# Soft mixture after the experts: a maximum of its own for each late tile row, rescaled products, tiles in six groups of four

**Profile.** How to read it: one execution, slowest core, us unless ns; L and a number is a source line. 1 busy time by engine, 2 the same in 40 slices (tenths; PEclk the granted TensorE clock), 3 DMA queues, 4 the chain that set the end, 5 groups by cost and what they waited for, 6 DMA issues and landing times.

```text
span 1015.0 us, 18111 instructions
## 1 busy us (share of the span) xinstructions
PE 998.0 (98%) x7080; PEld 947.1 (93%) x7080; DVE 357.0 (35%) x777; ACT 288.6 (28%) x610; POOL 123.5 (12%) x147
## 2 busy tenths in 40 slices
PE   8999999999999999999999999999999999999995
PEld 6899999999999999999999999999999999999843
DVE  6665646556543222222222222222222222222333
ACT  6543443343423311111123111111331222222323
POOL 3541221122101400000023000000330000000000
PEclk9999999999999999999999999999999999999998
DMA  9753333432303110000003000000030005011785
GB/s 188 188 105 67 71 73 67 91 67 59 78 13 137 72 54 1 0 0 0 1 1 121 2 0 0 0 0 0 0 125 2 1 1 187 0 62 64 248 312 187
DMA packets 131187, 67.06 MB, mean 66 GB/s; under 512 B 106928, under 2 KB 126896, under 8 KB 131120
## 3 DMA queue, kind: packets, MB, share of 16 engines
q1 hardware_dynamic: 126480, 63.87, 22.9%
q10 hardware_dynamic: 4640, 2.31, 0.8%
HBM read 56.72 MB, written 4.72 MB: 61 GB/s over the span
## 4 chain that ended last, share of the span: by engine, by line
PE 94%; DVE 2%; SPq 2%; DMA 1%; ACT 1%; issue 0%; DVEq 0%; ACTq 0%
PE ph L1703 14%; PE po L1722 13%; PE po L1724 13%; PE po L1723 13%; PE ph L1705 13%; PE ph L1704 13%; PE pair L1651 2%; PE pc L1679 2%; PE pc L1685 1%; PE pair L1661 1%; PE ph L1939 1%; PE po L1954 1%; PE pair L1633 1%; PE pair L1637 1%; PE pair L1785 1%; SPq L750 1%
## 5 line engine op out<-in xcount | busy, mean ns | idle before, releaser
L1312 DVE SCALAR_TENSOR_TENSOR h_lo<-ph,h_hi 128x384 fp32r<-128x384 f32 x256 | 142.7, 558 | 503.2 <-ACT h_hi L1034 502.0
L1034 ACT ACTIVATE h_hi<-ph 128x384 fp32r<-128x384 f32 x256 | 126.0, 492 | 508.4 <-PE ph L1705 508.3
L1703 PE MATMUL ph<-xT,w_hi 128*128 128x384 f32 (+1 forms) x768 | 263.6, 343 | 0.4 <-DVE xT L1293 0.4
L1722 PE MATMUL po<-w_hi,h_hi 128*128 128x384 f32 x768 | 259.9, 338 | 0.1
L1705 PE MATMUL ph<-xT,w_lo 128*128 128x384 f32 (+1 forms) x768 | 257.1, 335 | 0.0
L1724 PE MATMUL po<-w_hi,h_lo 128*128 128x384 f32 x768 | 257.0, 335 | 0.0
L1704 PE MATMUL ph<-xT,w_hi 128*128 128x384 f32 (+1 forms) x768 | 257.0, 335 | 0.0
L1723 PE MATMUL po<-w_lo,h_hi 128*128 128x384 f32 x768 | 256.8, 334 | 0.0
L1703 PEld LDWEIGHTS ph<-xT,w_hi 128*128 128x128 f32 x768 | 144.2, 188 | 6.0 <-issue 4.8
L1722 PEld LDWEIGHTS po<-w_hi,h_hi 128*128 128x128 f32 x768 | 144.2, 188 | 2.3 <-issue 1.5
L1704 PEld LDWEIGHTS ph<-xT,w_hi 128*128 128x128 f32 x768 | 144.4, 188 | 0.0
(11 more groups left out here) (296 smaller groups left out, 754.3 us busy)
## 6 DMA issues: line engine op xcount, KB each, us to landing
v<-in_moe_w_dram SPq DMA_DIRECT2D x12, 1536.0 KB, 9.8
raw<-in_moe_w_dram SPq DMA_DIRECT2D x6, 1536.0 KB, 8.6
q_in<-in_q_dram SPq DMA_DIRECT2D x48, 96.0 KB, 2.6
v_in<-in_v_dram SPq DMA_DIRECT2D x48, 96.0 KB, 2.6
k_in<-in_k_dram SPq DMA_DIRECT2D x47, 96.0 KB, 2.6
f_in<-in_f_logit_dram SPq DMA_DIRECT2D x43, 96.0 KB, 2.6
x_raw<-yT SPq DMA_DIRECT2D x46, 72.0 KB, 2.2
v<-in_moe_w_dram SPq DMA_DIRECT2D x6, 512.0 KB, 4.9
```

The source lines that it names most:

```text
L1034: a.activation(h_hi[:, f % 2, :], ph[f % 2][:, 0:BLK], ACT.Relu).then_inc(h_hi_done, 1)
L1312: d.scalar_tensor_tensor(out=h_lo[:, f % 2, :], in0=ph[f % 2][:, 0:BLK], scalar=0.0, in1=h_hi[:, f % 2, :].bitcast(F32), op0=ALU.max, op1= ...
L1703: t.matmul(bank, wh, xh, start=(kk == 0), stop=False, skip_group_check=True)
L1722: t.matmul(bank, hh, w2_hi[:, f, :], start=(f == 0), stop=False, skip_group_check=True)
```

**Old kernel.**

- median of 3: 1016.57 us (1016.51 to 1016.9)
- the profiled execution, its time: 1016.71 us
- its span: 1015.0 us
- TensorE clock granted, mean: 0.996
- PE busy: 998.0 us, 98% of the span
- DVE busy: 357.0 us, 35%
- ACT busy: 288.6 us, 28%
- chain that ended last: PE 94%, DVE 2%, SP's queue 2%, DMA 1%, ACT 1%

**Task.**

```python
def _moe2_ref(x, phi, w1, w2):            # x: 3072 x 384, phi: 384 x 32
    logits = x @ phi
    d = np.exp(logits - logits.max(0, keepdims=True))   # over all rows, for each slot
    d /= d.sum(0, keepdims=True) + 1e-09
    slot_input = (d.T @ x).reshape(8, 4, 384)
    for e in range(8):
        slot_out[e] = np.maximum(slot_input[e] @ w1[e], 0.0) @ w2[e]
    c = np.exp(logits - logits.max(1, keepdims=True))   # over the slots, for each row
    c /= c.sum(1, keepdims=True) + 1e-09
    return c @ slot_out.reshape(32, 384)
```

**Patch.**

- Tiles 18 to 20 ("half 6") and 21 to 23 ("half 7") each get maxima of their own: 96 partitions (3 tiles x 32 slots) of the logits as they come out of the product by phi, reduced along the 128 rows. The exps are made in that layout, 96 x 128, with the negated maximum as ScalarE's bias, and then turned. Half 6 does this inside the last block.
- The early maximum is put on four copies of the slots. The three columns of maxima are joined on one partition by two matmuls and one reduction of 4 x 32 x 8 values; a matmul spreads the result over 128 partitions, and three exps give the factor of each row for early, half 6 and half 7.
- ScalarE scales the early products; two scalar_tensor_tensor instructions add the two late groups, each with its factor. Sums of the exps go the same way.
- Early tiles in the groups are 0 to 15; tiles 16 and 17 go with the late ones, so there are six groups of four.
- VectorE takes each of the last block's three sums when that one is done, not when all are. TensorE turns them before the first early products. The last logits are made transposed (phi stationary), as the others are. One of three copies of the turned rows moves from ScalarE to VectorE; the copy of the last rows into the common buffer goes, as the late product reads them where they are.
- The inverse of the sums is computed on 128 partitions, without a matmul to spread it; row sums of all 24 tiles are taken in one reduction.

The diff, cut (removed lines are in the code above; constants that number the steps are left out):

```diff
...
                     a.activation(logit[:, 0:EARLY], logit[:, 0:EARLY], ACT.Exp).then_inc(act_early, 1)
+                    act.wait_ge(dve_early, E_MINUS)
+                    a.activation(exp6T[:], logitT[:], ACT.Exp, bias=minus[0:BT * SLOTS, 0:1]).then_inc(act_early, 1)
...
+            act.wait_ge(lt_filled, 2 * B - 1)
+            for s in (0, 2):
+                act.wait_ge(xt_filled, BT * (2 * B - 1) + s + 1)
+                a.activation(x2T[:, :, s * P:(s + 1) * P], last_turned[s], ACT.Copy).then_inc(xt_taken, 1)
+            act.wait_ge(l_filled, 2 * B)
+            act.wait_ge(dve_c, D_MINUS)
+            a.activation(exp7T[:], bST[0:BT * SLOTS, 0:P], ACT.Exp, bias=minus[0:BT * SLOTS, 1:2]).then_inc(act_c, 1)
+            a.activation(logit7T[:], bST[0:BT * SLOTS, 0:P], ACT.Copy).then_inc(act_c, 1)
+            act.wait_ge(dve_early, E_COLS)
+            act.wait_ge(pe_c, PE_TOP)
+            for c in (2, 0, 1):
+                a.activation(shrink[:, c:c + 1], ph[1][:, 0:1], ACT.Exp, bias=maxima[:, c:c + 1], scale=-1.0).then_inc(act_c, 1)
+            act.wait_ge(pe_c, PE_EARLY)
+            act.wait_ge(act_c, A_SHRINK - 2)
+            a.activation(slot_sb[:], ph[0][:, 0:DM], ACT.Copy, scale=shrink[:, 2:3]).then_inc(act_c, 1)
...
                 n = 2 * b + half
+                final = last and isinstance(b, int) and n == 2 * B - 1
+                if not final:
+                    dve.wait_ge(o_step, step_of(e, b, half, FT - 1) + 1)
...
                 for s in range(BT):
+                    if final:
+                        if s < BT - 1:
+                            dve.wait_ge(last_sum, s + 1)
+                        else:
+                            dve.wait_ge(o_step, step_of(e, b, half, FT - 1) + 1)
...
                                     ALU.max).then_inc(dve_early, 1)
+                    dve.wait_ge(dve_early, 1)
+                    d.tensor_copy(max4[:], logit[:, NT, :].unsqueeze(1).broadcast_to([P, 4, SLOTS])).then_inc(dve_early, 1)
+                    d.memset(exp_sums[:], 0.0).then_inc(dve_early, 1)
...
+                    d.tensor_reduce(maxima[:, 2:3], bT[:, 0:P], AX.X, ALU.max).then_inc(dve_early, 1)
+                    for c in range(2):
+                        d.tensor_reduce(maxima[BT * SLOTS:P, c:c + 1], bT[BT * SLOTS:P, 0:P], AX.X, ALU.max).then_inc(dve_early, 1)
...
+                    d.tensor_reduce(part_sum[:], dexp[:, 0:EARLY].rearrange("p i s -> p s i"), AX.X,
                                     ALU.add).then_inc(dve_early, 1)
+                    dve.wait_ge(lt_taken, 2 * B - 1)
+                    d.tensor_reduce(maxima[0:BT * SLOTS, 0:1], logitT[:], AX.X, ALU.max).then_inc(dve_early, 1)
+                    dve.wait_ge(dve_early, E_MINUS - 1)
+                    d.tensor_scalar(minus[0:BT * SLOTS, 0:1], maxima[0:BT * SLOTS, 0:1], -1.0, None, ALU.mult).then_inc(dve_early, 1)
+                if f == 6:
+                    dve.wait_ge(act_early, 3)
+                    d.tensor_copy(dexp[:, EARLY:EARLY + BT, :],
+                                  bSY[:, P:P + BT * SLOTS].rearrange("p (a s) -> p a s", s=SLOTS)).then_inc(dve_early, 1)
+                    dve.wait_ge(dve_early, 3)
+                    d.tensor_reduce(exp_sums[0:BT * SLOTS, 0:1], exp6T[:], AX.X, ALU.add).then_inc(dve_early, 1)
...
+                    d.tensor_copy(exp_sums[BT * SLOTS:P, 0:1], bT[BT * SLOTS:P, 0:1]).then_inc(dve_early, 1)
...
+            dve.wait_ge(lt_filled, 2 * B - 1)
+            dve.wait_ge(xt_filled, BT * (2 * B - 1) + 2)
+            d.tensor_copy(x2T[:, :, P:2 * P], last_turned[1]).then_inc(xt_last, 1)
+            LATE_ROWS = slice(0, BT * SLOTS)
+            dve.wait_ge(l_filled, 2 * B)
+            n = step(d.tensor_reduce(maxima[LATE_ROWS, 1:2], bST[LATE_ROWS, 0:P], AX.X, ALU.max))
+            dve.wait_ge(dve_c, D_MAX)
+            n = step(d.tensor_scalar(minus[LATE_ROWS, 1:2], maxima[LATE_ROWS, 1:2], -1.0, None, ALU.mult))
+            dve.wait_ge(pe_c, PE_ROWS)
+            n = step(d.tensor_reduce(top_row[:], bSY[0:1, 0:2 * P].rearrange("p (g s) -> p s g", s=SLOTS).unsqueeze(1)
+                                     .broadcast_to([1, 4, SLOTS, 2 * P // SLOTS]), AX.X, ALU.max))
+            dve.wait_ge(pe_c, PE_EXPS)
+            n = step(d.tensor_copy(dexp[:, NT - BT:NT, :], bT[:, 0:BT * SLOTS].rearrange("p (a s) -> p a s", s=SLOTS)))
+            dve.wait_ge(act_c, A_EXPS)
+            n = step(d.tensor_reduce(exp_sums[LATE_ROWS, 1:2], exp7T[:], AX.X, ALU.add))
+            dve.wait_ge(dve_c, n)
+            dve.wait_ge(dve_early, E_SUM)
+            dve.wait_ge(act_c, A_SHRINK)
+            n = step(d.tensor_tensor(shrunk[:, 0:2], exp_sums[:], shrink[:, 0:2], ALU.mult))
+            dve.wait_ge(dve_c, n)
+            n = step(d.tensor_reduce(shrunk[:, 2:3], shrunk[:, 0:2], AX.X, ALU.add))
+            dve.wait_ge(pe_c, PE_LOGITS)
+            d.tensor_copy(logit[:, NT - BT:NT, :],
+                          bST[:, 0:BT * SLOTS].rearrange("p (a s) -> p a s", s=SLOTS)).then_inc(l_taken, 1)
...
+            dve.wait_ge(dve_c, n)
...
+            dve.wait_ge(act_c, A_EARLY)
+            for c, there in enumerate((PE_HALF6, PE_LATE)):
+                dve.wait_ge(pe_c, there)
+                if c:
+                    dve.wait_ge(dve_c, n)
+                n = step(d.scalar_tensor_tensor(out=slot_sb[:], in0=po[c][:, 0:DM], scalar=shrink[:, c:c + 1],
+                                                in1=slot_sb[:], op0=ALU.mult, op1=ALU.add))
...
+            n = step(d.tensor_scalar(col_inv[:], bT[:, 0:1], 1e-9, None, ALU.add))
+            dve.wait_ge(dve_c, n)
+            n = step(d.reciprocal(col_inv[:], col_inv[:]))
...
+            n = step(d.tensor_reduce(row_sum[:], logit[:, 0:NT], AX.X, ALU.add))
...
                 mm = t.matmul(bank, hl, w2_hi[:, f, :], start=False, stop=(f == FT - 1), skip_group_check=True)
+                if isinstance(g, int) and g == step_of(E - 1, B - 1, 1, FT - 1) and s < BT - 1:
+                    mm.then_inc(last_sum, 1)
...
+            def logits():
+                for kk in range(KT):
+                    for s in range(BT):
+                        mm = t.matmul(bST[s * SLOTS:(s + 1) * SLOTS, 0:P], phi_sb[:, kk, :], x2T[:, kk, s * P:(s + 1) * P],
+                                      start=(kk == 0), stop=(kk == KT - 1))
+                return mm
...
+                    pe.wait_ge(dve_early, E_COLS if f == 2 else E_DEXP)
...
+                    logits().then_inc(lt_filled, 1)
...
                     pe.wait_ge(lt_taken, n + 1)
+                    if isinstance(n, int) and n == 2 * B - 2:
+                        pe.wait_ge(act_early, 3)
+                        t.transpose(bSY[:, P:P + BT * SLOTS], exp6T[:], ident[0:BT * SLOTS, 0:BT * SLOTS])
...
+                    t.transpose(bT[:, 0:P], max4[:].rearrange("p r s -> p (r s)"), ident[:]).then_inc(pe_early, 1)
...
+                    t.matmul(bSY[:, 0:SLOTS], maxima[0:SLOTS, 2:3].broadcast_to([SLOTS, P]), ident[0:SLOTS, 0:SLOTS],
...
+                    t.matmul(bT[BT * SLOTS:P, 0:1], part_sum[:], ones_f[:, 0:1], start=True, stop=True).then_inc(pe_early, 1)
...
+            def early_slots_of(i0):
+                for i in range(i0, i0 + 4):
...
+                                  x2v[:, i, :], start=(i < 4), stop=(i >= EARLY - 6))
...
+            def late_slots_of(bank, tiles):
+                for j, (i, rows) in enumerate(tiles):
+                    mm = t.matmul(bank[SLOTS * j:SLOTS * (j + 1), 0:DM], dexp[:, i, :], rows, start=True, stop=True)
+                return mm
+            pe.wait_ge(h_lo_done, step_of(E - 1, B - 1, 1, FT - 1) + 1)
+            for s in range(BT):
+                turn_rows(2 * B - 1, 1, s)
...
+            early_slots_of(0)
+            pe.wait_ge(xt_taken, BT * (2 * B - 1) + 2)
+            pe.wait_ge(xt_last, 1)
+            pe.wait_ge(lt_taken, 2 * B - 1)
+            logits().then_inc(l_filled, 1)
+            n = step(early_slots_of(4))
...
+            pe.wait_ge(dve_early, E_MINUS)
+            pe.wait_ge(dve_c, D_MAX)
+            for c in range(2):
+                mm = t.matmul(bSY[0:1, c * P:(c + 1) * P], maxima[:, c:c + 1], ident[:], start=True, stop=True)
+            n = step(mm)
+            pe.wait_ge(act_c, A_EXPS)
+            n = step(t.transpose(bT[:, 0:BT * SLOTS], exp7T[:], ident[0:BT * SLOTS, 0:BT * SLOTS]))
+            early_slots_of(8)
+            pe.wait_ge(dve_c, D_TOP)
+            n = step(t.matmul(ph[1][:, 0:1], top_row[:].rearrange("p r s -> p (r s)"), ones_f[0:1, 0:1], start=True, stop=True))
+            pe.wait_ge(act_c, A_LOGITS)
+            n = step(t.transpose(bST[:, 0:BT * SLOTS], logit7T[:], ident[0:BT * SLOTS, 0:BT * SLOTS]))
+            n = step(early_slots_of(12))
...
+            pe.wait_ge(x2_copied, 2 * B - 1)
+            n = step(late_slots_of(po[0], [(i, x2v[:, i, :]) for i in (18, 19, 20, 16)]))
+            pe.wait_ge(dve_c, D_EXPS)
```

(110 more changed lines are left out.)

87 lines of the change are left out of this document (13 added, 74 removed).

**Predicted.** TensorE was taken to bound the kernel to the last block's end, then a handoff chain of 12.24 us. Its steps put the first product at about 969.9 instead of 971.7, 1.8 us earlier, so 1014.8 us, range 1013.8 to 1016.2.

**After the run.** About level: a run takes 0.18% less time than it did.

The changed kernel takes 1015.09 us (median of 19 executions, 1014.24 to 1016.52), the kernel before 1016.90 us (19, 1016.16 to 1017.84) in the same comparison. The ratio is 0.9982, interval [0.9975, 0.9989]: 1.8 us less.

A forecast was written before the change was run, and what follows sets the result against it.

The forecast's parts named there:

- a chain of handoffs between three engines: Kernel before, last block's end to the slot experts' first product: TensorE, VectorE and ScalarE hand over in turn, 12.24 us.
- The front: Just behind the last block: earlier sums, turned rows first and short logits end the logits at 962.5, not 963.7; 1.2 us won.
- with their waits: Last logits of the kernel before: their 1.93 us was said to include waits, against 0.79 us with phi stationary.
- They only fill waits: Early and late products in the stretch: 4.7 us in six groups against about 5.8, but said only to fill waits.
- The new wait on one partition: Behind the logits: reducing 1024 values on one partition takes 1.2 us, and only one group of products fits under it.
- The end: Last part of the stretch: additions done at 968.7, slots turned and copied by 969.9, first product at about 969.9 us.
- The step in the last block: Inside the last dense block: the added transpose costs a further 0.2 us.
- The strong case for the other side: Reduction at four times the rate per value, added steps holding TensorE: 4 to 6 us more, about 1019; slower 0.07.

**Why the prediction was right, and where its reasons were not.**

The forecast was 1014.8 us, within 0.2% of the kernel before as the likeliest case; measured were 1015.09 against 1016.90 us, ratio 0.9982. It put the stretch from the last dense block's end on TensorE to the slot experts' first product at 10.4 us (959.46 to 969.9); it measured 10.40 us for 12.24. The size and the place of the gain were right. The reason given for the kernel before, a chain of handoffs between three engines with waits in it, was not.

**The main cause.** TensorE was busy for 12.13 of the 12.24 us of this stretch and less work on it is what shortened it: 2.65 us less, of which 1.84 us are won and the rest came back as waits. 1.25 us of the work is that of the last logits (2.09 us with the turned rows stationary, 0.84 with phi stationary and three tiles side by side). 1.22 us is that of the products of the 24 tiles (6.09 us in ragged runs, 4.87 in six full groups of four). Two runs show both at work: in the kernel before with the new order in front, making the logits the short way took the stretch from 12.65 to 11.87 us; in the changed kernel, seven groups for six took it from 10.40 to 10.82.

**The front, 1.2 us forecast.** The prediction gave it to three things: sums that VectorE takes one by one before the block ends, turned rows ahead of the first products, and the short logits. VectorE's reduction of the logits starts 2.93 us behind the block's end, and started 4.27 behind it: 1.34 us, so the size holds. But the earlier sums and the new order are no gain in themselves. Put alone into the kernel before, they made the stretch 0.41 us longer (12.65 us): TensorE's work stayed at 12.09 us, and it waited 0.45 us for the first sum, where a group of products had filled the time. With the short logits added it took 11.87 us. In the changed kernel, with both put back it takes 0.84 us more (11.24 us), and 0.87 more with the sums alone put back. There TensorE does not wait for the first sum, since VectorE's row sums of the early tiles no longer stand before it. Whether the short logits or the moved row sums make the front pay there was not separated: no run has the short logits with the old front, and none moves the row sums alone. The prediction also read 1.93 us for the old logits as work "with their waits". They were work: 2.12 us when all turned rows were ready.

**"They only fill waits", said of the products.** This step failed. There was no wait in the kernel before to fill; the rows of its chain were all TensorE's, one behind another, and I took a schedule that kept it busy for one with room. The prediction's own 5.8 us for the runs against 4.7 for six groups were 1.1 us of work that it then did not count. In the changed kernel, too, a seventh group (0.64 us more work) lengthened the stretch by 0.42 us. The sum came out all the same, since its times (the spread maximum, the factors, the last group, the additions) were placed one behind another along the new kernel and not taken from this argument.

**The new wait on one partition.** The prediction had 1.2 us for the reduction of 1024 values, from 1.07 ns a value; 1.21 us were measured, and done twice it makes the stretch 1.13 us longer. TensorE waited 0.27 us for it behind the one group that it had been given. With the maximum taken once over 256 values and copied the stretch is 0.37 us shorter.

**The end.** The prediction had both scaled additions done at 968.7 us, 9.2 us behind the block's end, and the first product 1.2 us later. Measured were 9.0 (969.26 and 960.26) and 1.4: two misses of 0.2 us that cancel, which is luck. That the additions also wait for VectorE's late logits and row maxima was right: from 967.05 us to the first addition at 967.91 the chain goes through these, 0.86 us. Moving the additions ahead of them alone gave 10.62 us, as the late combine weights are then what the first product waits for. With these weights moved behind the first products as well, and with the cheaper maximum, it took 9.84 us.

**The step in the last block, 0.2 us.** The added transpose costs 0.09 us on the chain. The prediction names 0.2 us for it, but the 1014.8 us do not hold them: they are 1016.57 less the 1.8 us of the stretch. The strong case for the other side (a one-partition reduction at four times the rate, TensorE held in the last block) did not occur in any part.

The total moves with the stretch: 1.84 us less there, 1.8 in the medians. One thing stays open: single executions of the changed kernel differ by up to 2.3 us (1014.24 to 1016.52). The two profiles of it differ ahead of the stretch (its start at 960.26 and 961.67 us), profiles of its edits in the last output transfers too, and the runs here do not say why.

**What to carry to other kernels.**

Before pricing an order, count the critical engine's busy time in the stretch itself. At 12.13 of 12.24 us less work helped, and an earlier start alone made it worse; at 9.48 of 10.40 us order paid as well. When work is moved ahead, look at what the engine that feeds it has to do just then. For small matmuls look at which operand is stationary: here the one with few columns paid, with several tiles side by side, and groups filled before they are issued. Where a gain is smaller than the spread of whole executions, compare the stretch between two events that both kernels have.

**What the runs showed of the hardware.**

- The last logits are 18 fp32 matmuls in the trace. They took 2.12 us with 128 stationary and 32 moving columns (118 ns each), and 0.79 us with 32 stationary and 128 moving columns in three column groups (44 ns each), both at a granted clock of 1.00, the upper of its two levels. I had not expected the load of the stationary side to decide it so fully. The loads have rows of their own in the trace, first the long form, then the short one:

```profile
962.42 2.08 PEld L1822 LDWEIGHTS pc<-phi_sb,x2T 128*128 128x128 f32 x18 [0.62 <-ACT x2T L1115]
```

```profile
963.50 0.59 PEld L1884 LDWEIGHTS pc<-x2T,phi_sb 128*32 128x32 f32 x18 [0.49 <-ACT x2T L1115]
```

  The 18 loads fill 2.08 us in the one form, 116 ns each, and 0.59 us in the other, 33 ns each. The Trainium skill ("TensorE: Matmul & The Clock Gate", section "LDWEIGHTS (loading the stationary operand)") says that this load costs by its columns, about 0.83 ns each, whatever the rows: an estimate of 107 ns for 128 columns and 27 ns for 32. The trace agrees: its loads take 8% and 23% more than that.
- Runs of two, three and four tiles, with 32 stationary columns for each tile, took TensorE 0.77, 0.78 and 0.78 us: four groups of columns half filled cost as much as full ones. With a seventh group of two, and one tile fewer in each of the two last groups, the busy time rose by 0.64 us.
- A VectorE reduction on one partition took 1.21 us for 1024 values and 0.41 us for 256. Reading each value four times to get four copies cost 0.8 us, and a copy to three places took 0.24.
